# Hidden layer of the expert tiles turned by queue transfers and VectorE squares, first layer one tile ahead

## What was changed

TensorE no longer turns h. When both halves of ReLU are done, SyncE issues four transfers from SBUF to SBUF that move quarters of h to partition blocks of 32, and VectorE turns the 32x32 squares into PSUM with two `transpose` instructions. The rows of w2 are ordered on the host to fit. On ScalarE and VectorE the turning, the high and the low part of h move one tile ahead and stand behind both refills; ScalarE now issues the loads of the raw weights, each behind VectorE's split of the half before it. `mm2` writes two PSUM banks in turn. SyncE runs its loop for all 33 tiles, the last ones on increments that ScalarE and VectorE give at the end.

```diff
+            def h_by_quarter(t):
+                sp.wait_ge(s_relu, 2 * t + 2)
+                if t:
+                    sp.wait_ge(s_th, 2 * t)
+                if t >= NT0:
+                    sp.wait_ge(s_hq, 16 * QT * t)
+                for b in range(QT):
+                    sp.dma_start(h_q[b * QL:(b + 1) * QL, :].rearrange("i (a f) -> i a f", a=QT),
+                                 h_sb[:, b * FE // QT:(b + 1) * FE // QT]).then_inc(s_hq, 16)
+            for t in range(NT):
+                h_by_quarter(t)
+            sp.wait_ge(s_hq, 16 * QT * NT)
...
+            def load_next(r, which, e):          # ScalarE
+                raw_w, loaded, split, src = ((raw1, s_r1, s_w1, w1), (raw2, s_r2, s_w2, w2))[which]
+                for p in range(2):
+                    cols = slice(p * HALF // 2, (p + 1) * HALF // 2)
+                    act.wait_ge(split, 2 * r + p + 1)
+                    act.dma_start(raw_w[:, cols], src[bass.ds(e, 1), :, cols].rearrange("o p n -> (o p) n")
+                                  ).then_inc(loaded[p], 16)
...
-                h_high(j)
-                    refill(j - 1, 1, before)
-                    relu(j + 1, 0)
-                    relu(j + 1, 1)
+                relu(j + 1, 0)
+                relu(j + 1, 1)
                 if ahead >= 2:
                     tile_x_high(j + 2)
-                    refill(j + 1, 0, after)
+                refill(j - 1, 1, before)
+                refill(j + 1, 0, after)
+                h_high(j + 1)
...
-            h_high(final)
+            act.sem_inc(s_relu, 2 * (NT - NT0))
...
+            def h_transposed(t):                 # VectorE
+                dve.wait_ge(s_hq, 16 * QT * t + 16 * QT)
+                for n in range(2):
+                    if not (isinstance(t, int) and t == 0):
+                        dve.wait_ge(s_tlo, 2 * t + n - 1)
+                    squares = h_q.rearrange("p (a k l) -> p a k l", a=QT, l=QL)[:, :, 4 * n:4 * n + 4, :]
+                    dve.transpose(ps_th[n].rearrange("p (k i a) -> p a k i", a=QT, i=QL), squares).then_inc(s_th, 1)
...
-                h_low(j)
-                    refill(j - 1, 1, before)
                 if ahead >= 2:
                     tile_x_low(j + 2)
-                    refill(j + 1, 0, after)
+                refill(j - 1, 1, before)
+                refill(j + 1, 0, after)
+                h_transposed(j + 1)
+                h_low(j + 1)
                 scale_y(j, q, sc)
...
                     mm1(j + 1, 0, nvisit, npar)
-                h_transpose(j, ahead == 0)
-                if ahead >= 1:
                     mm1(j + 1, 1, nvisit, npar)
                 if ahead >= 2:
                     x_transpose(j + 2, q, arrived)
                 visit, par = steer(j)
-                mm2(j, visit, par)
+                mm2(j, visit, par, ps_y2[q] if ahead else ps_yl)
...
-    nc = bacc.Bacc("TRN2", target_bir_lowering=False, num_devices=1)
+    nc = bacc.Bacc("TRN2", target_bir_lowering=False, num_devices=1, dynamic_dma_scratch_size=8192)
```

More of the change, by code:

```diff
@@ L56 @@
 SHIFT = P.bit_length() - 1
+QT = 4
+QL = P // QT
 T_DECAY = 0
@@ L128, in build @@
         th = [XS[:, 1, a, 0:FE] for a in range(2)]
+        GSf = GS[:].bitcast(F32).rearrange("p b a t -> p (b a t)")
+        h_q = GSf[:, 0:FE]
+        y_last = sb("y_last", [P, D], F32)[:]
         ARENA = 47 * 256
@@ L167, in build @@
         stage = [arena[:, at:at + HALF // 2] for at in (R_W1, R_IDX - HALF // 2)]
-        y_last = h_sb[:, 0:D]
         used[0] = R_IDX
@@ L179, in build @@
         refill_i = part(TJ).bitcast(I32)
-        expert_i = part(E).bitcast(I32)
+        expert_i = part(E + 1).bitcast(I32)
         ntile_i = part(2).bitcast(I32)
@@ L245, in build @@
         ps_th = [ps[:, 1, :], ps[:, 2, :]]
-        ps_tx, ps_y2 = ps[:, 0, :], ps[:, 5, :]
+        ps_tx = ps[:, 0, :]
+        ps_y2, ps_yl = [ps[:, 5, :], ps[:, 6, :]], ps[:, 7, :]
         ps_rank0, ps_inv0 = ps[:, 2, 0:(EC + 1) * E], ps[:, 1, 0:5 * TA]
@@ L290, in build @@
         s_m2, s_y = sem("mm2_done"), sem("y_scaled")
+        s_hq = sem("h_by_quarter")
         def at1(j):
@@ L419, in first_weights @@
                     sp.dma_start(stage[n % 2], weight_half(n // 2, n % 2, e0)).then_inc(s_r0[n % 2], 16)
[L421 to L428, removed]
             def one(i, half, attend, first):
@@ L517, in scatter @@
             def scatter(t, q):
-                pool.wait_ge(s_y, t + 1)
+                pool.wait_ge(s_y, t + 2)
                 pool.sem_inc(s_turn, 1)
@@ L573, in _ @@
             pool.wait_ge(s_jc, final + 1)
-            pool.wait_ge(s_y, final + 1)
+            pool.wait_ge(s_y, final + 2)
             pool.sem_inc(s_turn, 1)
@@ L702, in relu @@
                 if not (isinstance(t, int) and t == 0):
-                    act.wait_ge(s_th, 2 * t)
+                    act.wait_ge(s_hq, 16 * QT * t)
                 act.activation(h_sb[:, n * 512:(n + 1) * 512], ps_h1[n], ACT.Relu).then_inc(s_relu, 1)
@@ L737, in refill @@
                 with act.If(flag > 0):
-                    visit = act.value_load(visit_i[0:1, at1(j)], min_val=0, max_val=E - 1)
+                    visit = act.value_load(visit_i[0:1, at1(j)], min_val=0, max_val=E - 3)
                     par = act.value_load(parity_i[0:1, at1(j)], min_val=0, max_val=1)
@@ L744, in refill, with tile, expert @@
                     split_high(visit + 2, bass.ds(par, 1), which)
-            def tile(j, ahead=2, refills=True):
-                if refills and ahead >= 1:
-                    before, after = steer(j - 1), steer(j + 1)
-                h_high(j)
-                if refills and ahead >= 1:
-                    refill(j - 1, 1, before)
-                if ahead >= 1:
-                    relu(j + 1, 0)
-                    relu(j + 1, 1)
+                    load_next(visit + 2, which, act.value_load(expert_i[0:1, at1(visit + 3)], min_val=0, max_val=E - 1))
+            def load_next(r, which, e):
[5 more added lines that the diff above has]
+                                  ).then_inc(loaded[p], 16)
+            def tile(j, ahead=2):
+                before, after = steer(j - 1), steer(j + 1)
+                relu(j + 1, 0)
+                relu(j + 1, 1)
                 if ahead >= 2:
                     tile_x_high(j + 2)
-                if refills and ahead >= 1:
-                    refill(j + 1, 0, after)
-            for j in range(1, TA):
-                tile(j, refills=False)
+                refill(j - 1, 1, before)
+                refill(j + 1, 0, after)
+                h_high(j + 1)
+            def expert(r):
+                return act.value_load(expert_i[0:1, r:r + 1], min_val=0, max_val=E - 1)
+            for j in range(1, TA):
+                h_high(j)
+                relu(j + 1, 0)
+                relu(j + 1, 1)
+                tile_x_high(j + 2)
+                if j == 1:
+                    act.wait_ge(s_tabs, 1)
+                    load_next(0, 0, expert(1))
+                elif j == 2:
+                    act.wait_ge(s_gs, 1)
+                    load_next(0, 1, expert(1))
                 if j >= TA - 2:
                     split_high(1, 1, j - (TA - 2))
-            act.wait_ge(s_tabs, 1)
+                    load_next(1, j - (TA - 2), expert(2))
             refill(TA, 0, steer(TA))
+            h_high(TA)
             with act.Fori(TA, NT0 - 1) as j:
@@ L768, in _ @@
             n_tiles = act.value_load(ntile_i[0:1, 0:1], min_val=NT0, max_val=NT)
-            final = act.value_load(ntile_i[0:1, 1:2], min_val=NT0 - 1, max_val=NT - 1)
             def ending(j):
@@ L778, in _ @@
             ending(NT0)
-            h_high(final)
+            act.sem_inc(s_relu, 2 * (NT - NT0))
+            for p in range(2):
+                act.wait_ge(s_r1[p], 16 * E)
+                act.wait_ge(s_r2[p], 16 * E)
         @block.vector
@@ L784, in _ @@
             dve.sem_inc(s_lgc, 1)
+            dve.sem_inc(s_y, 1)
             dve.wait_ge(s_dec, 16)
@@ L902, in route_constants @@
                 go(dve.memset(refill_i[:, 0:TA], 0))
+                go(dve.memset(expert_i[:, E:E + 1], 0))
                 done(dve.tensor_scalar(lim, iota[:, 0:NCH], float(P), None, ALU.mult))
@@ L971, in first_expert @@
                 done(dve.reduce_sum(number, by(pairs, E), AXX))
-                dve.tensor_copy(expert_i, number).then_inc(s_visits, 1)
+                dve.tensor_copy(expert_i[:, 0:E], number).then_inc(s_visits, 1)
             def early_slots():
@@ L1090, in scale_y @@
                     dve.wait_ge(s_sc[q], sc)
-                dve.tensor_scalar(y_sb[q], ps_y2, gate_s[:, at1(t)], None, ALU.mult).then_inc(s_y, 1)
+                dve.tensor_scalar(y_sb[q], ps_y2[q], gate_s[:, at1(t)], None, ALU.mult).then_inc(s_y, 1)
             def route_tiles():
@@ L1112, in route_tiles @@
                 go(dve.reduce_sum(tile_f, by(tmp, E), AXX))
+                tile_x_low(2)
                 place(EC, NCH, late)
@@ L1170, in _ @@
```

(46 more changed lines are left out.)

## The program it belongs to

```python
logits = x @ w_gate                      # 3072 x 8
expert_idx = np.argmax(logits, axis=1)
gate_w = probs[np.arange(N), expert_idx]
for e in range(E):                       # E = 8, w1[e] 512 x 1024, w2[e] 1024 x 512
    mask = expert_idx == e
    xe = x[mask]
    h = np.maximum(xe @ w1[e], 0.0)
    ye = h @ w2[e]
    out[mask] = gate_w[mask, None] * ye
```

## Baseline

| what | value |
|---|---|
| time, median of 3 runs | 1011.65 us (1011.43 to 1011.76) |
| profiled execution, its own time and its span | 1011.04 us, 1009.3 us |
| TensorE (PE) busy | 984.3 us, 98% |
| VectorE (DVE), ScalarE (ACT) busy | 49%, 43% |
| chain that ended last | TensorE 90%, DVE 4%, ACT 2% |
| turning of h, L1456, 128x128 matmuls against the identity | 232, 8 for a tile |
| low part of turned h, L1084, DVE 128x512 | 685 ns each |
| weight split, L692 on ACT and L1074 on DVE, 128x2048 | 28 of each, 1910 and 2288 ns |
| ACT idle before L692, by "issue" | 9.9 us in 11 places |
| x_rows store, 256 KB, from issue to landing | 4.9 us |
| granted TensorE clock | 0.995 |

### Profiler output for the unedited kernel

The page is one execution under the profiler, slowest core; times in us unless marked ns, Lnnn a source line. Parts: engine busy times, 40 slices in busy tenths (PEclk is TensorE's granted clock), DMA queues, the critical chain, the costliest instruction groups (busy, mean ns, idle before and its releaser), DMA issues.

```text
span 1009.3 us, 17631 instructions
## 1 busy us (share of the span) xinstructions
PE 984.3 (98%) x5968; PEld 852.7 (84%) x5969; DVE 495.3 (49%) x1003; ACT 435.1 (43%) x756; POOL 136.5 (14%) x171
## 2 busy tenths in 40 slices
PE   6999999999999999999999999999999999999995
PEld 5888888888888888898888988888888888888884
DVE  3653455455455456456366597554223424345553
ACT  2764444444543544534544546333223323335442
POOL 3012101001001001001000002021111211211210
PEclk9999999999999999999999999999999999999998
DMA  8523211112112012012021014146111212452830
GB/s 330 188 104 127 73 32 54 52 35 73 39 40 79 28 47 84 23 52 83 4 71 44 32 43 146 53 175 243 43 42 47 111 42 68 182 200 65 339 125 21
DMA packets 28774, 91.83 MB, mean 91 GB/s; under 512 B 4062, under 2 KB 4190, under 8 KB 23584
## 3 DMA queue, kind: packets, MB, share of 16 engines
q1 hardware_dynamic: 23904, 76.48, 21.4%
q0 software_dynamic: 4800, 14.42, 4.4%
HBM read 78.30 MB, written 13.89 MB: 91 GB/s over the span
## 4 chain that ended last, share of the span: by engine, by line
PE 90%; DVE 4%; ACT 2%; issue 2%; DMA 1%; DVEq 0%; POOL 0%; SPq 0%; ACTq 0%; POOLq 0%
PE ps L1357 25%; PE ps L1340 25%; PE ps L1446 16%; PE ps L1471 13%; PE ps L1253 3%; PE ps L1456 3%; PE ps L1261 2%; PE ps L1430 1%; PE ps L1278 1%; ACT W L692 1%; PE ps L1270 1%; DVE arena L859 1%; DMA arena<-x_rows,arena 1%; DMA arena<-table 1%; DVE W L1074 0%
## 5 line engine op out<-in xcount | busy, mean ns | idle before, releaser
L1357 PE MATMUL ps<-W,GS 128*128 128x512 f32 x1152 | 280.0, 396 | 1.8 <-DVE GS L848 1.8
L1340 PE MATMUL ps<-XS,W 128*128 128x384 f32 x1536 | 278.9, 336 | 2.1 <-DVE XS L811 1.6
L1340 PEld LDWEIGHTS ps<-XS,W 128*128 128x128 f32 x1536 | 269.4, 188 | 8.0 <-DVE XS L811 1.8
L1357 PEld LDWEIGHTS ps<-W,GS 128*128 128x128 f32 x1152 | 212.3, 188 | 51.0 <-issue 3.1
L1446 PE MATMUL ps<-W,XS 128*128 (+1 forms) x696 | 172.4, 397 | 2.4 <-DVE XS L1078 2.4
L844 DVE SCALAR_TENSOR_TENSOR arena<-ps,arena 128x384 f32<-128x384 f32 x128 | 71.1, 556 | 204.3 <-ACT arena L642 204.2
L1471 PE MATMUL ps<-W,XS 128*128 (+1 forms) x696 | 165.7, 393 | 1.2 <-DVE XS L1084 1.2
L638 ACT ACTIVATE arena<-ps 128x384 f32<-128x384 f32 x128 | 62.8, 490 | 221.7 <-PE ps L1340 189.0
L1446 PEld LDWEIGHTS ps<-W,XS 128*128 128x128 f32 x696 | 129.3, 190 | 29.7 <-issue 4.5
L1471 PEld LDWEIGHTS ps<-W,XS 128*128 128x128 f32 x696 | 128.5, 188 | 27.0 <-issue 1.4
L859 DVE CUSTOM_DVE_ANT_0 arena<-arena 128x512 bf16<-128x512 f32 x168 | 118.3, 743 | 0.0
(11 more groups left out here) (167 smaller groups left out, 591.9 us busy)
## 6 DMA issues: line engine op xcount, KB each, us to landing
arena<-w SPq DMA_DIRECT2D x32, 1024.0 KB, 6.3
arena<-kT SPq DMA_DIRECT2D x24, 256.0 KB, 2.9
arena<-qT SPq DMA_DIRECT2D x24, 256.0 KB, 3.3
arena<-v SPq DMA_DIRECT2D x24, 256.0 KB, 4.3
arena<-k SPq DMA_DIRECT2D x24, 256.0 KB, 4.4
x_rows<-arena SPq DMA_DIRECT2D x24, 256.0 KB, 4.9
arena<-w_out SPq DMA_DIRECT2D x4, 1024.0 KB, 5.0
arena<-w_in SPq DMA_DIRECT2D x3, 1024.0 KB, 5.0
```

Source lines behind the costliest of these rows:

```text
L1340: last = pe.matmul(ps_h[g % 2], w_in_s[a][:, g // 4, k_, (g % 4) * P:(g % 4 + 1) * P], xs[half][b][:, k_, :], start=(k_ == 0 and a + b == ...
L1357: last = pe.matmul(ps_x[s], GS[:, g % 2, a, s * P:(s + 1) * P], w_out_s[b][:, g, :], start=(g == 0 and a + b == 0), stop=(g == GF - 1 and ...
```

## Measured

The edit cost 0.61% of the run time.

The changed kernel takes 1018.43 us (median of 6 runs, 1014.47 to 1020.37) against 1011.54 us (1010.97 to 1011.76): a ratio of 1.0061, with a 95% interval of 1.004 to 1.0083. It is slower by 0.6%, and its runs spread over 6 us where those of before spread over 1 us in this set, and over up to 4.3 us in later ones.

What follows compares the result with a forecast made beforehand. TensorE was taken to bound the expert stage: 1011.65 - 22.9 + 5 + 7 + 2 + 2 + 1 = 1005.8 us. Since stalls overlap in part, the forecast was 1004 us, range 993 to 1013.

Steps and rivals of the forecast that it cites:

- the four empty rounds: Program end, behind the last tile: four rounds of transfers take 16 to 20 us against 15.3 us before, costing 2 us.
- TensorE's saving: Expert stage: TensorE no longer turns h, 0.79 us a tile, so 22.9 us less over 29 tiles.
- The transposes on VectorE: Turning of h in the expert stage: estimated from VectorE's 0.69 us for 128x512.
- The strongest way to the other side: VectorE's strided transposes into PSUM take 1.5 us each, refill tiles stall 2 us more: about 1020 us; slower overall 0.16.
- Tiles with one refill: Expert stage: h ready near 17 us, just in time; 0.5 us allowed in each of 11 tiles, 5 us.
- The tile with two refills: Expert stage: second refill waits in ScalarE's order for VectorE, h comes near 24, a stall of about 7 us.
- The last tile: Stage end: a refill stands ahead of its h, so its `mm2` gains nothing and loses some 2 us.
- The routing at the start of the stage: Stage start: with VectorE waiting for the first transfers, routing costs 1 us.

## Review

### Why the prediction was wrong

I forecast 1004 us (993 to 1013), faster; it became 1018.4 us, slower. **The main cause is the end of the program:** four rounds of transfers that move nothing of use, one after another, behind the last tile. Without them the kernel took 1003.2 us, 15.3 us less; with four more it took 1039.2 us, 20.8 us more.

My terms added up to 1005.8 us: up to the start of the last second layer they gave 7.9 us of gain, and behind it 2 us of loss. In the profile the last second layer starts 5.9 us earlier than before, 2 us short of that, and 12.4 us are lost behind it. So some 10 us of the miss lie in one term.

- **The step that failed: "the four empty rounds ... take 16 to 20 us from there against the 15.3 us that the kernel before had left: 2 us".** A little more than half of it is the start. I let the rounds begin with the last second layer (988.1 us), but the first needs an increment that stands behind ScalarE's loop, and ScalarE gives it at 993.5 us, 5.8 us after its last piece of work. The length was short as well: 19.0 us from the first issue to the last and another 3.3 us to the end of the span, 22.3 us where I had 16 to 20. So 5.4 + 19.0 + 3.3 = 27.7 us follow the start of the last second layer, where 15.3 us did before: 12.4 us of loss, not 2.
- **A term that was missing: the scratch.** I gave no price to the smaller scratch for dynamic transfers. Alone, in the kernel before, it gives 5.0 us (1006.35 us); put back to its default in the changed kernel without the rounds, it costs 5.6 us. While the rounds run, it is hidden: behind the start of the last second layer come 27.7 us with the rounds, 12.8 us without them, and 16.7 us without them and with the default scratch. Step by step through the measured kernels the 1018.4 us are 1011.4 - 5.0 (scratch) - 3.2 (turning, net) + 15.3 (rounds) = 1018.5.
- **That the kernel without the rounds comes to 1003.2 us, next to my 1004, is luck.** 5.0 us of it are the scratch, which I had at nothing. My terms without the rounds promised 7.9 us from the turning; it gave 3.2 us, and 2.8 us with the default scratch.
- **TensorE's saving held.** I reckoned 0.79 us a tile for the turning; a plain tile went from 12.24 to 11.37 us, 0.87. Over 19 tiles in the middle, waits of before included, 19.0 us came in.
- **The transposes on VectorE held.** My estimate of 0.69 us each was 703 ns. The strongest way to the other side that I named, 1.5 us each and some 1020 us, did not come, though the time is near it; the slower side was reached by another road.
- **Tiles with one refill: the sum held, and not by my mechanism.** I allowed 0.5 us in each of 11, 5 us; the trace shows ten from 770 us on, the last tile among them. Inside the loop most had no wait at all and one waited 0.6 us. At another a gather of x, which took 8.7 us, held TensorE up for 1.8 us, its second layer waited 1.1 us more and ran 1.5 us longer than a plain one at a low clock. That is 5.0 us, nearly all at one tile, and with the later weight loads left out that tile had no wait.
- **The tile with two refills: right mechanism, size about right, one consequence missed.** I forecast a stall of 7 us. In the profile it is 5.1 us, and the second layer behind it ran 8.29 us instead of 5.74 us at a granted clock of 0.67: 7.7 us in all. With the loads issued behind both refills the wait fell to 0.6 us and the kernel without empty rounds went from 1003.2 to 997.4 us.
- **The last tile: size right.** I said "some 2 us" lost. TensorE stands still for 5.1 us ahead of the last second layer, where before 2.8 us passed from the end of one second layer (991.27) to the start of the last (994.03) with the turning in between: 2.3 us. The clock, 0.71 in the 7.9 us of the last second layer, adds 2.2 us, but only where no empty rounds stand behind it: with them the end goes by ScalarE's increment, which does not wait for that layer.
- **The routing at the start of the stage (1 us)** can't be seen: the first second layer starts at 649.2 us in the profile and started at 649.3 us before, and in the other versions of the changed kernel between 646.8 and 650.7 us.
- **The slow clock had no term.** Behind the stalls ahead of the last second layer it costs 1.5 + 1.5 + 2.6 = 5.6 us (second layers of 7.27, 7.22 and 8.29 us). An estimate from these rows closes: 28 tiles at 0.87 us give 24.4 us, TensorE's waits from 640 us on grew from 4.1 to 17.1 us, and the clock took 5.6 us; 24.4 - 13.0 - 5.6 = 5.8 us of gain at the start of the last second layer, where 5.9 us were measured.
- **Contention was missing in the sum.** I took the transfers as alone. With the later weight loads left out, the kernel without rounds fell by another 6.2 us, to 997.0 us, and with the loads behind both refills by 4.2 us, to 993.2 us. The fourth tile, whose transfers share the engines with the first weight loads, waited 3.0 us, which I had nowhere. Whether the late gather is slow by the shared transfer engines alone, or also by standing in GpSimd's order behind a scatter of a late y, was not taken apart.

So the turning brought some 23 us in principle and 3 us net; the rest went into stalls at a few tiles, where refills, h and weight loads meet, and into the slow clock behind them.

### What to carry to other kernels

Work that is off the path inside a loop is on the path behind it: a loop whose rounds wait for one another and that runs to a fixed upper bound costs a full round trip, 5.2 us here, for every empty round, so end it by the count. When an engine issues a load that waits for another engine, everything behind it in program order waits too; put such waits behind the work that others need. Price a change's small print, such as a buffer size, by a run of its own: here 5 us of it were hidden under 15 us.

### What the runs showed of the hardware

- The size of the scratch for dynamic transfers moves the end of the program: from the issue of the last indirect scatter to the end of the span it was 7.8 us with the default and 3.4 to 3.5 us with 8192. The Trainium skill, "SBUF — State Buffer", section "SBUF size: 192, 224, or 256?", says what the scratch holds, the descriptor rings of GpSimd's transfers, and no time. The scatter's own packets are through 2.0 us after its issue with either size; behind them no engine works and no packet moves, for 5.9 us with the default and 1.5 us with 8192. What passes in that time isn't in the records, and stays open.
- Moving 512 KB from SBUF to SBUF in 1 KB pieces took, from the ReLUs to the first transpose, 5.7 to 6.9 us at quiet tiles, and 12.0 to 12.9 us at six tiles where the loads of 2 MB of weights were issued beside it on another queue (at the one shown, within 2.2 us).
- VectorE's 32x32 transposes of 128x512 f32 into PSUM, with a stride of four elements, take 703 ns, hardly more than a plain subtraction of the same shape (685 ns).
- After most stalls of over 2 us TensorE's clock is granted at a lower level for part of the next work: 0.71 on average over the last second layer, between its levels of 1.2 and 2.4 GHz, where it was 1.00 in an undisturbed tile. In the profile of the changed kernel the second layers behind its four longest stalls (3 to 5 us, one in two parts) took 7.2 to 8.3 us instead of 5.7 us, so a stall cost its length and 1.5 to 2.6 us more. Not every stall does: behind 2.3 us of waiting the fourth second layer took 7.3 us in the kernel without rounds and later loads, and behind 2.4 us it took 5.7 us in the one in which the loads also stand behind both refills.
